# Reordered steps in a fused attention, wave and gated-attention kernel: pieces, wave, products, gate and one load's queue

## The diff under test

Six parts, all of order or queue; the arithmetic is the same.

1. The pieces of `ch` come before those of `qk`.
2. After the last pair of round 0, `theta` 0 is evicted and `trig` 0 put right after its last matmuls, and the turning of token chunk NT+1 moves from there (in a `wide` tile) into the wave, after `wave` 0 0, in `turned` tiles.
3. In the first wave, `wave` 0 is no longer cut by output; `trig` 3 and 4, the `split`s and `products` 3 and 4 are spread among the waves, and pieces 2 to 8 come later.
4. In each body, `rank` moves from slot 3, behind the first half of `qk` 2, to the end of slot 2, and `gate` from before `norm` of the second head to the end of slot 3.
5. In each body's slot 9, `products` 0 moves from the middle of `theta` 4 to the front, ahead of the turning of the first head's probabilities.
6. The load of `v` for pair 1 in round 0 goes from ScalarE's queue back to SyncE's.

```diff
-PIECES = [..., ("wo", 0), ("qk", 0), ("ch", 0), ("ch", 1), ("qk", 1)]
+PIECES = [..., ("wo", 0), ("ch", 0), ("ch", 1), ("qk", 0), ("qk", 1)]
...
              ("theta", 0, 0, KC - 1), ("theta", 1, 0, KC - 1), ("xu", PAIRS - 1), ("done", "wtok", NT, "wide"),
-             ("done", "wtok", 1, "wide"), ("theta", 0, KC - 1, KC), ("theta", 1, KC - 1, KC), ("wtok", NT + 1, "wide"),
-             ("done", "theta", 0), ("done", "theta", 1), ("done", "wtok", NT + 1, "wide"), ("trig", 0), ("trig", 1)]
+             ("theta", 0, KC - 1, KC), ("done", "theta", 0), ("trig", 0), ("theta", 1, KC - 1, KC), ("done", "theta", 1),
+             ("done", "wtok", 1, "wide"), ("trig", 1)]
...
 FIRST_WAVE = at_once(theta(2)) + [("products", 0)] + at_once(theta(3)) + [("products", 1), ("split", 0)] + at_once(theta(4)) \
-    + [("trig", 2), ("split", 1), ("products", 2), ("wave", 0, 0, 0, 2), ("wave", 0, 1, 0, 2), ("trig", 3), ("trig", 4),
-       ("split", 2), ("products", 3), ("wave", 0, 0, 2, 3), ("wave", 0, 1, 2, 3), ("split", 3), ("products", 4),
-       ("wave", 1, 0), ("split", 4), ("piece", 2), ("piece", 3)] + late_wtok(2) + [("wave", 1, 1)] + late_wtok(NT + 2) \
-    + [("piece", 4), ("wave", 2, 0)] + late_wtok(3) + [("wave", 2, 1)] + late_wtok(NT + 3) + [("wave", 3, 0), ("piece", 5)] \
-    + late_wtok(4) + [("wave", 3, 1), ("piece", 6), ("piece", 7), ("wave", 4), ("piece", 8), ("mix", KC - 1)]
+    + [("trig", 2), ("split", 1), ("products", 2), ("wave", 0, 0)] + late_wtok(NT + 1) \
+    + [("trig", 3), ("wave", 0, 1), ("split", 2), ("products", 3), ("wave", 1, 0)] + late_wtok(2) \
+    + [("trig", 4), ("wave", 1, 1)] + late_wtok(NT + 2) + [("split", 3), ("products", 4), ("wave", 2, 0)] + late_wtok(3) \
+    + [("split", 4), ("wave", 2, 1)] + late_wtok(NT + 3) + [("piece", 2), ("wave", 3, 0)] + late_wtok(4) \
+    + [("piece", 3), ("piece", 4), ("wave", 3, 1), ("piece", 5), ("piece", 6), ("wave", 4), ("piece", 7), ("piece", 8),
+       ("mix", KC - 1)]
...
-    [v_of(4), halves("qk", 0)[:1], halves("qk", 0)[1:]],
-    [halves("qk", 2)[:1] + [("rank",)], [("gexp",)] + halves("qk", 2)[1:], halves("qk", 1)[:1] + [("gate",)]],
+    [v_of(4), halves("qk", 0)[:1], halves("qk", 0)[1:], [("rank",)]],
+    [halves("qk", 2)[:1], [("gexp",)] + halves("qk", 2)[1:], halves("qk", 1)[:1], [("gate",)]],
...
-    [[], [("theta", NT - 1, 0, 2), ("products", 0), ("theta", NT - 1, 2, KC)],
-     at_once(out_of(1)) + [("done", "theta", NT - 1), ("products", 1)],
+    [[("products", 0)], theta(4), at_once(out_of(1)) + [("done", "theta", 4), ("products", 1)],
      [("split", 0)] + at_once(out_of(2, 3, 4))],
...
-                elif kind == "tail" and r == 0 and step[2] == 0:
-                    load_values(act, 0, 1)
...
+                    if r == 0 and step[2] == 0:
+                        load_v(r, 1)
```

More of the change, by code:

```diff
@@ L42 @@
 ROUND = 12582912.0
-PIECES = [("theta", 0), ("theta", 1), ("vg", 0), ("vg", 1), ("wo", 0), ("qk", 0), ("ch", 0), ("ch", 1), ("qk", 1)]
+PIECES = [("theta", 0), ("theta", 1), ("vg", 0), ("vg", 1), ("wo", 0), ("ch", 0), ("ch", 1), ("qk", 0), ("qk", 1)]
 STAGE_N = 3
@@ L245 @@
 FIRST_WAVE = at_once(theta(2)) + [("products", 0)] + at_once(theta(3)) + [("products", 1), ("split", 0)] + at_once(theta(4)) \
-    + [("trig", 2), ("split", 1), ("products", 2), ("wave", 0, 0, 0, 2), ("wave", 0, 1, 0, 2), ("trig", 3), ("trig", 4),
-       ("split", 2), ("products", 3), ("wave", 0, 0, 2, 3), ("wave", 0, 1, 2, 3), ("split", 3), ("products", 4),
-       ("wave", 1, 0), ("split", 4), ("piece", 2), ("piece", 3)] + late_wtok(2) + [("wave", 1, 1)] + late_wtok(NT + 2) \
-    + [("piece", 4), ("wave", 2, 0)] + late_wtok(3) + [("wave", 2, 1)] + late_wtok(NT + 3) + [("wave", 3, 0), ("piece", 5)] \
-    + late_wtok(4) + [("wave", 3, 1), ("piece", 6), ("piece", 7), ("wave", 4), ("piece", 8), ("mix", KC - 1)]
+    + [("trig", 2), ("split", 1), ("products", 2), ("wave", 0, 0)] + late_wtok(NT + 1) \
[4 more added lines that the diff above has]
+       ("mix", KC - 1)]
 PROLOGUE = [("warm", 3, "acc", 1)] + [PREP[0] + ("acc",)] + PREP[1:] \
-    + alone_steps(S1_UNITS, [[], [("piece", 0)], [("piece", 1)], []]) + LAST_PAIR + FIRST_WAVE + [("weights", 8)]
+    + alone_steps(S1_UNITS, [[], [("piece", 0)], [("piece", 1)], []]) + LAST_PAIR + FIRST_WAVE + [("weights", 7)]
 FILL = [
@@ L300, in psum_uses @@
     if k == "wave":
-        return ["wide"] * 2 + ["acc"] * 2 if step[1:4] in ((0,), (0, 0), (0, 0, 0)) else []
+        return ["wide"] * 2 + ["acc"] * 2 if step[1:] in ((0,), (0, 0)) else []
     return {"out": ["acc"], "products": ["turned"], "mix": ["wide"], "channel": ["acc"],
@@ L639, in load_half @@
                 .then_inc(s[f"qk_loaded{slot}"], 16)
[L641 to L669, removed]
         @block.sync
@@ L677, in load_v @@
             def load_v(r, p):
-                load_values(sp, r, p)
+                slot = p % 2
+                one = v[bass.ds(r, 1), 2 * p:2 * p + 2, :, :]
+                if local(p):
+                    sp.dma_start(raw_v[0:LQ, slot, 0, :].rearrange("p (h d) -> p h d", h=2),
+                                 one[:, :, 0:LQ, :].rearrange("a h p d -> (a p) h d"))\
+                        .then_inc(s[f"v_loaded{slot}"], 16)
+                    for hh in range(2):
+                        cols = slice(hh * D, (hh + 1) * D)
+                        first = LQ - STRIDE
+                        sp.dma_start(raw_v[0:LQ, slot, 1:L_T, cols],
+                                     one[:, hh, first:first + LQ * (L_T - 1), :]
+                                     .rearrange("a (t p) d -> (a p) t d", p=LQ)).then_inc(s[f"v_loaded{slot}"], 16)
+                        first += LQ
+                        sp.dma_start(raw_v[LQ:P, slot, 1:L_T - 1, cols],
+                                     one[:, hh, first:first + LQ * (L_T - 2), :]
+                                     .rearrange("a (t p) d -> (a p) t d", p=LQ)[0:STRIDE])\
+                            .then_inc(s[f"v_loaded{slot}"], 16)
+                    sp.dma_start(raw_v[LQ:P, slot, L_T - 1, :].rearrange("p (h d) -> p h d", h=2),
+                                 one[:, :, S - STRIDE:S, :].rearrange("a h p d -> (a p) h d"))\
+                        .then_inc(s[f"v_loaded{slot}"], 16)
+                else:
+                    for t in range(S_T):
+                        n = min(R_T, STRIDE - R_T * t)
+                        for hh in range(2):
+                            part = one[:, hh, :, :].rearrange("a (j r) d -> (a r) j d", r=STRIDE)
+                            sp.dma_start(raw_v[0:n * R_N, slot, t, hh * D:(hh + 1) * D],
+                                         part[R_T * t:R_T * t + n, :, :]).then_inc(s[f"v_loaded{slot}"], 16)
             def emit(c, step, uses, note, r):
@@ L698, in emit @@
                     load_qk(r, step[2] + 2)
-                    if r == 0 and step[2] == 1:
+                    if r == 0 and step[2] == 0:
+                        load_v(r, 1)
+                    elif r == 0:
                         load_wtok(sp)
@@ L1265, in unread, with free @@
                            start=True, stop=True)
-                def free(k, n, of=uses):
-                    slot, _, earlier = of[n]
+                def free(k, n):
+                    slot, _, earlier = uses[n]
                     if earlier > 0:
@@ L1469, in emit @@
                     places = mix_places(w)
-                    o0, o1 = step[3:5] or (0, KC - 1)
                     for n, ch in enumerate(z_chunks(m)):
-                        if step[2:3] not in ((), (n,)):
+                        if step[2:] not in ((), (n,)):
                             continue
@@ L1476, in emit @@
                             pe.wait_ge(s["wt_lo"], WTOK_ORDER.index(ch) + 1)
-                        for o in range(o0, o1):
+                        for o in range(KC - 1):
                             if m == 0 and n == 0:
                                 for i in ((0,), (1,), (2, 3))[o]:
-                                    free(("wide", "acc")[i // 2], i, w)
+                                    free(("wide", "acc")[i // 2], i)
                             dst = [(place, (h * HALF, (h + 1) * HALF)) for h, place in enumerate(places[o])]
```

## The program it belongs to

```
# 1. attention, 8 heads of 64; heads 0-3 see the last 32 keys, heads 4-7 see keys of the same position mod 32
scores = where(mask[h], scale * q @ k.T, -1e9);  x = softmax(scores) @ v          # -> (B, S, 512)
# 2. wave layer
theta = x @ w_theta;  zr, zi = x * cos(theta), x * sin(theta)
u = x + einsum('ts,bsd->btd', w_tok_r, zr) + einsum('ts,bsd->btd', w_tok_i, zi)
x2 = u + maximum(u @ w_ch, 0)
# 3. four attention experts of width 64, the best two by a gate, causal
logits = x2 @ w_gate;  w = softmax over the top two of logits
for e in range(4):
    out += w[e] * (softmax_causal((x2 @ wq[e]) (x2 @ wk[e]).T) @ (x2 @ wv[e])) @ wo[e]
```

## Where the time went without the edit

| what | value |
|---|---|
| median of 3 runs | 586.02 us |
| the profiled execution, its own time | 586.84 us |
| its span | 585.0 us |
| PE busy | 548.8 us (94%) |
| DVE busy | 348.0 us (59%) |
| ACT busy | 259.3 us (44%) |
| POOL busy | 130.4 us (22%) |
| granted TensorE clock, mean | 0.991 |
| chain that ended last | PE 73%, DVE 15%, ACT 7%, issue 3% |

### Its profile

One profiled execution on the slowest core, in us unless ns is written; L12 is line 12 of the kernel. 1 busy time (PEld: TensorE's weight loads), 2 busy tenths in 40 slices (PEclk: granted clock), 3 DMA queues, 4 the chain that ended last, 5 costly groups with the idle time before them and its releaser, 6 DMA issues.

```text
span 585.0 us, 11660 instructions
## 1 busy us (share of the span) xinstructions
PE 548.8 (94%) x4473; PEld 468.8 (80%) x4473; DVE 348.0 (59%) x831; ACT 259.3 (44%) x774; POOL 130.4 (22%) x131
## 2 busy tenths in 40 slices
PE   6999999999999999999999999999999999998786
PEld 5777889989766799898866799898876799996555
DVE  1677856676779513676788622576778723344561
ACT  2774743556435531545533551455543551114242
POOL 3650800021312250013221250012322060000110
PEclk9999999999999999999999999999999999999879
DMA  9732046310000115121000014221000010000002
GB/s 219 198 92 74 1 126 152 77 29 21 2 1 2 72 23 120 41 55 28 3 0 2 37 47 113 62 46 31 8 2 1 34 49 1 1 1 1 1 0 82
DMA packets 73413, 27.13 MB, mean 46 GB/s; under 512 B 68624, under 2 KB 68624, under 8 KB 73360
## 3 DMA queue, kind: packets, MB, share of 16 engines
q1 hardware_dynamic: 68848, 24.38, 16.4%
q10 hardware_dynamic: 4512, 2.02, 1.4%
HBM read 21.67 MB, written 4.72 MB: 45 GB/s over the span
## 4 chain that ended last, share of the span: by engine, by line
PE 73%; DVE 15%; ACT 7%; issue 3%; POOL 1%; DVEq 0%; POOLq 0%; ACTq 0%
PE acc L1248 32%; PE wide L1248 14%; PE turned L1417 4%; PE wide L1320 4%; PE wide L1341 3%; PE turned L1361 3%; PE turned L1374 3%; DVE xt L1080 2%; PE turned L1391 2%; PE turned L1459 2%; ACT probs L877 2%; PE turned L1281 2%; DVE probs L1054 1%; DVE nmax L1023 1%; PE wide L1305 1%
## 5 line engine op out<-in xcount | busy, mean ns | idle before, releaser
L789 POOL TENSOR_TENSOR probs<-probs,rec 96x768 f32<-96x768 f32 (+1 forms) x16 | 21.7, 1354 | 203.1 <-DVE rec L1038 203.1
L870 ACT ACTIVATE probs<-wide,nmax 96x128 f32<-96x128 f32 (+1 forms) x176 | 61.3, 368 | 8.9 <-DVE nmax L1019 8.8
L885 ACT ACTIVATE pt<-turned 128x384 f32<-128x384 f32 (+3 forms) x64 | 30.8, 480 | 72.9 <-PE turned L1374 36.7
L877 ACT ACTIVATE probs<-wide,nmax 128x128 f32<-128x128 f32 (+4 forms) x72 | 39.0, 551 | 52.2 <-DVE nmax L1023 41.5
L798 POOL TENSOR_TENSOR probs<-probs,weight 128x128 f32<-128x128 f32 (+4 forms) x36 | 26.9, 767 | 155.6 <-DVE weight L1061 155.6
L1248 PE MATMUL wide<-w_tok_hi,z_hi 128*128 128x288 f32 x216 | 47.4, 300 | 0.0
L1248 PE MATMUL wide<-w_tok_hi,z_lo 128*128 128x288 f32 x216 | 46.0, 293 | 0.0
L1248 PE MATMUL wide<-w_tok_lo,z_hi 128*128 128x288 f32 x216 | 45.9, 293 | 0.0
L1023 DVE TENSOR_REDUCE nmax<-wide 128x1 f32<-128x128 f32 (+4 forms) x72 | 32.8, 512 | 16.9 <-PE wide L1346 16.9
L1248 PE MATMUL acc<-xu_hi,w_ch_hi 128*128 128x288 f32 x128 | 39.2, 306 | 2.0 <-DVE xu_lo L1150 2.0
L815 POOL TENSOR_TENSOR z_lo<-absf,z_hi 128x512 fp32r<-128x512 f32 x20 | 26.4, 1319 | 63.8 <-ACT z_hi L933 63.8
(11 more groups left out here) (190 smaller groups left out, 1479.5 us busy)
## 6 DMA issues: line engine op xcount, KB each, us to landing
raw_q<-in_q SPq DMA_DIRECT2D x32, 128.0 KB, 2.4
out<-o_sb SPq DMA_DIRECT2D x16, 256.0 KB, 2.0
raw_k<-in_k SPq DMA_DIRECT2D x28, 128.0 KB, 2.5
raw_v<-in_v SPq DMA_DIRECT2D x64, 31.5 KB
raw_v<-in_v SPq DMA_DIRECT2D x14, 120.0 KB
raw_r<-in_moe_w_tok_r SPq DMA_DIRECT2D x1, 1152.0 KB, 6.2
stage<-in_moe_w_theta ACTq DMA_DIRECT2D x2, 512.0 KB, 9.0
raw_i<-in_moe_w_tok_i SPq DMA_DIRECT2D x1, 1024.0 KB, 7.9
```

Of the source, the lines that this page charges most:

```text
L789: g.tensor_tensor(pr, pr, rec[0:rows, 1, 0:nt].unsqueeze(2).broadcast_to([rows, nt, w]), ALU.mult).then_inc(s["probs_pool"], 1)
L870: e = a.activation(probs[0:rows, hh, t * P:t * P + w], wide[slot][0:rows, t * P:t * P + w], ACT.Exp, bias=nmax[0:rows, hh, t:t + 1], accum ...
L877: e = a.activation(probs[:, hh, to0:to0 + n], wide[slot][:, at0:at0 + n], ACT.Exp, bias=nmax[:, hh, j:j + 1], accum_out=sums[:, hh, j:j + 1])
L885: ins = a.activation(dst, src, ACT.Copy)
```

## A guess before measuring

TensorE was taken to bound the kernel wherever the change acts, so an order could win only crumbs. 586.0 + 3.5 (slot 9) + 1.5 (round 0) gave 591 us; 590.6 was taken, range 587.0 to 594.0.

## Measured

Change in run time: +3.3%.

After the change the kernel takes 605.29 us (median of 4 runs, 602.80 to 607.31) against 586.43 us before, a ratio of 1.0328 (95% interval 1.029 to 1.0367): 19 us slower, outside the range that was forecast. The profiled execution took 605.35 us, its span 603.6 us.

What follows compares the result with a forecast made beforehand.

Steps and rivals of the forecast that it cites:

- the late weight pieces: Round 0's first wave: later pieces save a 1.26 us wait but crowd VectorE before mix, perhaps 0.5 to 1 us.
- rank and gate: In each body: they leave the chain before the last normalisation, rank delays a copy some 0.4 us; about zero.
- the new order of the wave: First wave: chunk NT+1 and products 4 each wait for tiles just filled, some 0.6 and 1.3 us.
- Slot 9: Each body: products 0 in front makes TensorE wait for a tile, 1.1 to 1.4 us a round, 3.3 to 4.2 in three.
- The other half of this step: In each body: rank and gate leave the chain before the last normalisation, where the wait is only 0.6 us.
- the waits that the forecast named: Round 0: moving chunk NT+1 costs about 0.65 us; in the wave it and products 4 wait some 0.6 and 1.3.
- the early trig: First wave: with the late pieces it saves waits, in the strongest opposite case, 584.5 us; chance of faster 0.11.
- Its own terms for round 0: Round 0: costs of the moved chunk, wave waits and crowding, less the 1.26 us wait saved; summed to about +1.5 us.
- The load that changed its queue: Load of v for pair 1 in round 0: its queue lies in slack, no time given.

Runs made afterwards that it cites:

- the bodies alone: The kernel before with only the changes of the bodies (rank, gate, products 0), round 0 as before: 595.55 us against 587.22, ratio 1.0137.

## Looking back

### Why the prediction was wrong

The forecast was slower, 590.6 us, with 587 to 594 as the range. The direction was right; the loss is 19 us and not 4.6. The main cause is that TensorE stands and then runs slower in places that the forecast put near nothing: some 7 us come from the late weight pieces (forecast at 0.5 to 1 us), some 5 us from rank and gate (forecast at about zero) and some 4 us from the new order of the wave. Slot 9, the forecast's largest term, gave 2.5 us. TensorE's clock, which no term of the forecast holds, is some 6 us of these.

1. **The largest part is the late weight pieces; the forecast gave them 0.5 to 1 us.** It counted only VectorE's work on the pieces before mix, the block of 54 matmuls that ends each wave. What it missed is that a load is asked for only when the piece three before it is done. With pieces 2 and 3 moved from the early to the late wave, the second half of `w_ch` could be asked for only at 92.9 us (before, the two halves were asked for at 74.6 and 78.7 us), and VectorE, which takes its steps in order, stood behind its landing before it evicted the last wave. TensorE waited 3.9 us and then ran mix in 9.99 us in place of 7.22. With the pieces alone put back into the changed kernel the ratio fell from 1.0328 to 1.0204, about 7 us; the late pieces alone in the old kernel cost 4.7 us (ratio 1.0086), because there they also save a wait in the wave and mix took 8.98 us.

2. **Rank and gate were forecast at about zero; they cost 5 us.** The forecast held that rank would delay one tile's copy by 0.4 us. Rank took 3.8 us where it was put, against 1.8 us before the change, because two of its comparisons, both operands in SBUF, ran beside GpSimd's two-input operations and took 1.18 and 1.32 us in place of 0.24. TensorE waited 2.0 us in each body, as long as the two comparisons were stretched. With rank and gate alone put back the ratio was 1.0238; with rank just one step earlier, still ahead of the same copy, all comparisons took 0.24 us, the wait was gone and the ratio was 1.0181. So the overlap was the cost and not the number of operations. The Trainium skill, page "SBUF — State Buffer", section "Who interferes with whom", says that a VectorE instruction with two SBUF inputs contends with a GpSimd instruction that reads SBUF, that the pair of ports they share is an exclusive lock, and that the order of issue decides who blocks; the trace agrees, each comparison started after GpSimd's operation and ended 0.1 us after it. The other half of this step held: with rank one step earlier and gate at its new place a body is 0.7 us shorter than with both at their old places (134.93 against 135.63 us). Without slot 9's 0.82 us (point 5) such a body would take about 134.1 us, against 134.8 before the change; that is an estimate, and this kernel was not tried.

3. **TensorE's clock was left out altogether.** Where TensorE had stood, its granted clock fell: to 0.72 over mix of round 0 (2.77 us more than before), to 0.66 from 155 to 160 us in body 1 after the 1.97 us wait behind rank, and to 0.90 from 62.6 to 80 us in the wave. Bodies 2 and 3 lost 2.3 us each, while the first lost 6.6, of which 2.77 is mix; the remaining 1.6 us goes with the dip behind rank. That dip does not come every time: of the twelve bodies profiled with this wait of 2.0 us, four were 1.4 to 1.6 us longer than the others (mix left out), and of the six bodies of the two kernels in which the wait had been taken away none was. All of it together is some 6 us, an estimate: the 2.77 and 1.6 us, and for the wave 0.10 of 17.4 us, 1.7 us. The Trainium skill, page "TensorE: Matmul & The Clock Gate", section "What's actually happening", says that the clock drops to half after idling; the trace agrees for the 3.9 us wait. That the waits lower the clock is read from what stands ahead of each dip, and was not tried by itself.

4. **The wave's order: the waits that the forecast named were there, and the costliest but one was not named.** Forecast were 0.65, 0.6 and 1.3 us. Measured were 0.81 us before theta 2, where it had been 0.18, then 0.89 us for chunk NT+1 and 1.42 us for products 4. Another 1.29 us, which the forecast left out, is the wait for wave 0's `acc` tile, from which VectorE still evicts theta 4. Two parts of the change meet there. `wave` 0, no longer cut by output, asks for that tile right behind its two `wide` ones, at 64.5 us and not at 66.0. And `trig` 0, moved forward, stands on ScalarE ahead of the high part of token chunk 1, for which VectorE stood idle for 1.13 us, so that its eviction of theta 4 ended at 65.64 us and not at 64.08. The forecast, which saw the early trig as a possible gain, had neither, nor the clock behind these waits. (Its own terms for round 0 add to 1.8 to 2.3 us; it took 1.5.) With the pieces put back, mix of round 0 still started 4.7 us later than before the change (95.19 against 90.53 us): 4.23 us of new waits, less the 1.26 us wait that went, and about 1.7 us of clock. The wave's order was not tried alone, nor its parts one by one.

5. **Slot 9, forecast as the largest term with 1.1 to 1.4 us a body, was right in its mechanism and too high.** Products 0 in front took a tile, and TensorE waited 1.37 us for it, while a wait of 0.53 us at another place went. With that slot alone put back a body is 0.82 us shorter (136.24 against 137.06 us), 2.5 us in all and not 3.3 to 4.2. TensorE came to the tile later than thought (the turning was behind products' own 0.43 us).

6. **The load that changed its queue was called slack, and the traces bear it out.** In the profile of the changed kernel TensorE waited 1.17 us for this load of `v`, where it had waited 0.60 us for a copy, and theta started 0.3 us later. But in four other profiles of kernels with the same queue (pieces put back, rank and gate put back, rank one step earlier, products 0 put back) it waited 0.60 us for the copy, as before the change. So the 1.17 us is of that one execution and not of the change. The queue was not tried alone.

Shares of the loss of 3.28%: the bodies alone cost 1.37%, the pieces, put back alone, give 1.24%, and 0.67% (3.9 us) is left for the wave's order with its clock, which agrees with the 4.7 us by which mix still started late.

### What to carry to other kernels

Before moving a weight's preparation, follow its load back: what frees the staging buffer, when the load can then be asked for, and which in-order engine will stand behind its landing with something that TensorE needs. When an operation is moved on VectorE, look at what GpSimd does in the new place; its length is not a constant. And a wait of TensorE of some microseconds may not be paid once: behind each wait of 3.9 us here the matmuls cost another 1.5 to 2.8 us at the lower clock.

### What the runs showed of the hardware

A 128x80 comparison of two SBUF operands on VectorE took 1.18 us when it started 0.16 us after a GpSimd tensor_tensor of 1.24 us, and 0.24 us alone. VectorE's copy of 126x252 from PSUM was not stretched beside GpSimd: in the kernel with rank one step earlier it took 0.41 us at 153.49 us, with GpSimd busy from 152.49 to 153.91 us. A single wait of 3.9 us lowered the granted clock over the next 10 us to 0.72 in one profile, and to 0.81 over 9 us in the kernel with the late pieces alone; mix, 7.22 us at the full clock, took 8.72 to 9.99 us in the five profiles with this wait. Waits of 1.29 and 0.89 us with 1.0 us of work between them were followed by matmuls at the lower clock too (0.50 granted from 67.7 to 71 us). After a wait of 1.97 us the clock fell in four bodies of twelve.
